# A second mixture's weight ring of 24 places instead of 12, with loads that wait for one gather

### What does this kernel compute?

```python
def _moe2_ref(x, expert_emb, tau, w1, w2):      # N, D, E, F = 1536, 512, 8, 1024
    ...
    expert_idx = np.argmax(logits, axis=1)
    ...
    for e in range(E):
        mask = expert_idx == e
        if not mask.any():
            continue
        h = np.maximum(x[mask] @ w1[e], 0.0)
        out[mask] = gate_w[mask, None] * (h @ w2[e])
    return out.astype(np.float32)
```

### What was edited?

The ring gets 24 places. The twelve further ones lie in a tensor of their own, `ring_b_more`, in memory that the first mixture used, and SyncE waits for all stores of the first mixture's result before it issues the steered slots' loads. A wait is put in so that the loads after the `w1` pieces of slot 2 (and, if slot 2 loads nothing, those of slot 3) are issued when slot 2's gather has landed; two waits that could not be reached with EARLY at 2 are taken out.

```diff
-    RING_B = 12
+    RING_B_FIRST = 12
...
+    RING_B = 24 if near else RING_B_FIRST
...
-        ring_b = sb("ring_b", [P, RING_B, PIECE], F32, second)
+        ring_b = sb("ring_b", [P, RING_B_FIRST, PIECE], F32, second)
...
         sent_gate = sb("sent_gate", [P, 3, G, SLOTS], BF16, second)
+        if near:
+            ring_b_more = sb("ring_b_more", [P, RING_B - RING_B_FIRST, PIECE], F32, second)
...
         def ring_b_piece(s, k):
-            slot = ring_b[:, (s * WP + k) % RING_B, :]
+            at = (s * WP + k) % RING_B
+            slot = ring_b[:, at, :] if at < RING_B_FIRST else ring_b_more[:, at - RING_B_FIRST, :]
...
             once.wait_ge(steered, 1)
+            for g in range(G):
+                once.wait_ge(stored[g], 16)
             sp_slots(eng, once, EARLY)
...
                 for k in range(WP):
                     n = s * WP + k
-                    if n == 0:
-                        for g in range(G):
-                            inside.wait_ge(stored[g], 16)
-                    if n == W1P:
-                        inside.wait_ge(gather[0], 16)
+                    if (s, k) in ((EARLY, W1P), (EARLY + 1, 0)):
+                        inside.wait_ge(gather[EARLY % 2], 16 * (EARLY // 2 + 1))
                     if n >= RING_B:
                         ps, pk = divmod(n - RING_B, WP)
                         inside.wait_ge(w1b_lo if pk < W1P else w2b_lo, half_nth(ps, pk))
```

### Where does the old version spend its time?

The page is one execution under the profiler, slowest core; times in us unless marked ns, Lnnn a source line. Parts: engine busy times, 40 slices in busy tenths (PEclk is TensorE's granted clock), DMA queues, the critical chain, the costliest instruction groups (busy, mean ns, idle before and its releaser), DMA issues. The chain is left out here.

```text
span 883.5 us, 12977 instructions
## 1 busy us (share of the span) xinstructions
PE 843.8 (96%) x4635; PEld 751.3 (85%) x4635; DVE 484.0 (55%) x943; ACT 424.4 (48%) x805; POOL 212.3 (24%) x260
## 2 busy tenths in 40 slices
PE   5699999999999999999999999999999899989996
PEld 4589999898989989898999989899898678767884
DVE  2775675652357465235757423654456765678452
ACT  4675664642445464334636323243354455566451
POOL 7775522411142241114322000100000211101210
PEclk9799999999999999999999999999999999999999
DMA  4631453431144253114334220464410655897250
GB/s 164 192 131 62 145 176 120 155 117 51 60 132 148 103 188 107 52 44 147 115 121 136 83 72 13 144 211 159 178 36 25 238 215 187 308 335 265 85 183 25
DMA packets 50140, 119.93 MB, mean 136 GB/s; under 512 B 5047, under 2 KB 5063, under 8 KB 50064
## 3 DMA queue, kind: packets, MB, share of 16 engines
q1 hardware_dynamic: 45760, 108.44, 35.4%
q0 software_dynamic: 2576, 7.39, 2.4%
q10 hardware_dynamic: 1728, 3.15, 0.9%
HBM read 112.67 MB, written 7.08 MB: 136 GB/s over the span
## 5 line engine op out<-in xcount | busy, mean ns | idle before, releaser
L1534 PE MATMUL bank<-xTh,w1h 128*128 128x384 f32 (+2 forms) x544 | 181.7, 334 | 5.3 <-DVE xTl L1276 5.3
L1536 PE MATMUL bank<-xTh,w1l 128*128 128x384 f32 (+2 forms) x544 | 179.9, 331 | 0.0
L1535 PE MATMUL bank<-xTl,w1h 128*128 128x384 f32 (+2 forms) x544 | 179.8, 331 | 0.0
L1534 PE MATMUL bank<-w2h,hTh 128*128 128x512 f32 x384 | 153.9, 401 | 0.0
L1000 ACT ACTIVATE hTh<-bank 128x384 fp32r<-128x384 f32 (+2 forms) x136 | 64.4, 473 | 181.3 <-PE bank L1536 181.1
L1536 PE MATMUL bank<-w2h,hTl 128*128 128x512 f32 x384 | 150.7, 392 | 0.0
L1535 PE MATMUL bank<-w2l,hTh 128*128 128x512 f32 x384 | 150.0, 391 | 0.0
L1290 DVE SCALAR_TENSOR_TENSOR hTl<-bank,hTh 128x384 fp32r<-128x384 f32 (+2 forms) x136 | 72.3, 532 | 112.1 <-ACT hTh L1000 111.5
L1534 PEld LDWEIGHTS bank<-xTh,w1h 128*128 128x128 f32 x544 | 103.6, 190 | 6.5 <-DVE xTl L1276 5.9
L1535 PEld LDWEIGHTS bank<-xTl,w1h 128*128 128x128 f32 x544 | 103.6, 190 | 0.6
L1536 PEld LDWEIGHTS bank<-xTh,w1l 128*128 128x128 f32 x544 | 103.5, 190 | 0.0
(11 more groups left out here) (220 smaller groups left out, 1494.2 us busy)
## 6 DMA issues: line engine op xcount, KB each, us to landing
ring_a<-w1a SPq DMA_DIRECT2D x52, 512.0 KB, 3.6
ring_a<-w2a SPq DMA_DIRECT2D x52, 512.0 KB, 4.4
ring_b<-w1b SPq DMA_DIRECT2D x36, 512.0 KB, 5.8
ring_b<-w2b SPq DMA_DIRECT2D x36, 512.0 KB, 8.8
raw_qk<-qk SPq DMA_DIRECT2D x48, 256.0 KB, 3.2
raw_v<-v SPq DMA_DIRECT2D x12, 256.0 KB, 2.7
x<-acc ACTq DMA_DIRECT2D x12, 256.0 KB, 2.0
raw_vs<-vsinks SPq DMA_DIRECT2D x2, 192.0 KB, 3.0
```

The source lines that it names most:

```text
L1534: eng.matmul(o, ah, bh, start=start, stop=False)
L1535: eng.matmul(o, ah, bl, start=False, stop=False)
L1536: return eng.matmul(o, al, bh, start=False, stop=stop)
```

### What were the times without the change?

| What | Value |
|---|---|
| Time, median of three runs | 882.33 us |
| The profiled execution's own time | 885.26 us |
| Its span | 883.5 us |
| TensorE matmul busy over the span | 843.8 us (96%) |
| VectorE busy, ScalarE busy | 484.0 us (55%), 424.4 us (48%) |
| ring_b loads over the span, 512 KB each | 36 of w1b, 36 of w2b |
| ring_b loads issued from 686.2 us on | 32 of w1b, 32 of w2b |
| TensorE's wait for the first gather of a steered slot (window 686 to 704 us) | 1.4 us, once |
| ScalarE's waits for w1b pieces to land (window 660 to 884 us) | 21.7 us, 21 times |

### What was predicted before the run?

It took loads to bound consecutive expert-changing slots of the second mixture, and TensorE slots without loads. 882.3 - 8.5 - 0.5 - 0.5 = 872.8, with 1 us taken off the gain: 873.8 us, range 870.0 to 878.5 in 8 cases of 10.

### Did it help?

The edit saved 1.6% of the run time.

The changed kernel took 868.96 us (median of four runs, 868.02 to 872.25) against 883.39 us before, where a fourth run of 889.61 us has joined the three whose median was 882.33 us: a ratio of 0.9844 with a 95% interval of 0.9813 to 0.9875. That is faster, and by more than the range forecast: its lower end was 870.0 us.

A forecast was written before the change was run, and what follows sets the result against it.

The forecast's parts named there:

- The main cause: Second mixture, consecutive expert-changing slots: a place comes free only when the slot one and a half before has been split.
- the two paces: Second mixture: 15.4 us a slot where consecutive slots load new experts, 12.3 us where nothing is loaded and TensorE sets the pace.
- The middle of the part: Consecutive expert-changing slots of the second mixture: three slots take about 37.8 us instead of 46.3, 8.5 us less.
- The estimate of 12.6 us for a slot: Expert-changing slot: VectorE's cycle of 12.0 us without idle, plus something like 0.6 us for ScalarE's first rounding.
- Ahead of and behind that stretch: Edges of the stretch of consecutive expert-changing slots: perhaps another 0.5 us goes.
- a chain between the engines: A hidden chain between ScalarE, VectorE and TensorE may hold some gain back; 1 us taken off the gain.
- The first gather: Waiting loads leave the first gather more bandwidth; TensorE waited 1.4 us for it, of which 0.5 us was counted as gain.
- the quiet stretch ahead of the burst: Stretch before 740 us, where few loads ran: with 24 places it can take the next slots' pieces in.
- The feared way to a slower kernel: Some 20 loads at once, 10 MB, crowd later gathers; TensorE waits for rows, ending near 885 us; slower given 0.04.

### Why was the prediction too cautious?

**The main cause, which the prediction named.** Slots that change their expert waited for their own `w1` weights, because a place came free too late. With 12 places a `w1` load was issued 3.4 to 4.8 us before the first of its pieces was rounded, the time that the piece took to land; with 24 it is issued 22.6 to 25.7 us ahead. The time from the first slot's scatter to the last one's went from 175.01 to 163.51 us, 11.5 us less, and ScalarE's 21.7 us of waits for `w1` pieces went to none. With the 24 places alone, without the wait for the gather, the same stretch took 163.55 us; with that wait alone and 12 places it took 173.79 us.

**What was right.** Faster, and through this wait; and the two paces that the forecast set against each other, some 15.4 us for a slot with loads (15.0 us measured between scatters) and 12.3 us for one paced by TensorE.

**What failed: the size, in three terms, all too small.**

- The middle of the part was to gain 8.5 us: "Three slots then take about 37.8 us". The estimate of 12.6 us for a slot added 0.6 us for ScalarE's first rounding to VectorE's work. VectorE's timeline shows an idle of 0.40 us there, within TensorE's pace: the slots took 12.28 us. Over the burst, the four slots in a row that change their expert, scatter to scatter, 9.5 us went (58.62 to 49.11 us).
- Ahead of and behind that stretch "perhaps another 0.5 us" was to go, and 1 us was taken off the whole for a chain between the engines that might come to light. From the first scatter to the burst 3.5 us went (50.10 to 46.61 us): isolated changes of expert there had lost time too, with ScalarE idle for 2.0 to 2.5 us before a rounding. Behind the burst 1.5 us came back (66.29 to 67.79 us): the scatter that a slot's wait had held back was followed more closely by the next (9.83 us before, 11.47 after). That leaves 2.0 us, and no hidden chain showed, with the slots at TensorE's 12.28 us. This is the larger miss: the terms of both points came to 8.5 + 0.5 - 1.0 = 8.0 us, and 11.5 us were measured.
- The first gather: "TensorE waited 1.4 us for it, of which I count 0.5". With the wait that lets it go first, steering to first scatter went from 16.54 to 14.90 us, with 12 places and with 24: 1.6 us. All of TensorE's wait went, not a third: the gathers of the first three steered slots landed after 6.5 us in the median before, and after 3.5 us with 12 places and the later loads held back.

The measured terms, 11.5 + 1.6 = 13.1 us, taken from the 882.33 us known beforehand give 869.2 us; 868.96 us was measured.

**What was right for a wrong reason.** The forecast said that the quiet stretch ahead of the burst "can take the next slots' pieces in". It did: 16.2 MB went over there against 10.1 MB before. But the gain does not need that much: with 16 places 12.1 MB went over there and the kernel took 869.07 us, and the burst itself moved 356 GB/s. What was missing was a load's lead over its use, not bandwidth.

**The feared way to a slower kernel did not come.** The fear was that gathers, crowded by loads in flight, would land late and TensorE wait for rows. Over the steered part a gather landed after 5.2 us in the median and 8.5 at most before, 5.4 and 7.7 after. TensorE waited for none after the change, since a gather is asked for about a slot ahead.

The Trainium skill, "Perfetto Trace Analysis", section "Optimization Strategy", says that the same gap repeating on the engine that should be saturated can mean that there is not enough memory for the next tile to be allocated, and names the buffer count. The trace agrees: TensorE's matmuls waited for `w1l` in 10 bouts of 1.4 us at most, and with 16 places instead of 12 none of these waits is left.

The Trainium skill, "DMA: Bandwidth & Descriptors", section "Issuing engines are not separate DMA queues", says that transfers started by different engines run on the same 16 DMA engines and interleave. The gathers agree with it: issued by GpSimd, those of the first three steered slots took 6.5 us in the median beside SyncE's loads in the kernel before, and 3.5 us with the same 12 places when the later loads were held back.

**What is, as far as shown, no work of the change.** The two profiled executions differ by 17.2 us, more than the medians (14.4), because the one of before reached the steering 4.1 us later. The kernel with the wait for the gather alone reached it at 682.12 us with the same work ahead of it. From the steering to the last scatter, the traces show 13.1 us less than before for the changed kernel, 11.9 for the 24 places alone, 2.9 for the wait alone and 13.1 for 16 places; the medians show 14.4, 11.7, 2.7 and 13.7. So the medians hold little or nothing of the 4.1 us. What the traces show of where those 4.1 us went is TensorE's clock, in the next section but one.

### What carries over to other kernels?

Read a ring by the lead it gives each kind of piece: which earlier piece holds its place, when that is released, and whether issue to use then covers issue to landing; a mean of transferred bytes does not show it. Here four places more (12 to 16, 869.07 us) were as good as twelve (868.96 us). When a resource is freed, expect the stretch to fall to the pace of the next engine, 12.28 us here, and take that pace from slots where it already rules rather than adding margins for chains that no row shows.

### What did the runs show of the hardware that was not expected?

TensorE's granted clock fell once in the short waits for weights, and not in each slot that had them. Of the kernel before (window, its length; TensorE, its weight loads, VectorE, ScalarE, GpSimd busy; granted clock, DMA share, GB/s):

```profile
776.00:780.00 4.00, 2.02 (x8) 1.00 (x7) 3.76 (x4) 3.52 (x6) 0.00 (x0) 1.00 1.04 400
...
792.00:796.00 4.00, 3.14 (x8) 1.88 (x9) 3.88 (x5) 3.76 (x6) 0.00 (x0) 0.77 1.04 396
796.00:800.00 4.00, 4.00 (x16) 3.15 (x16) 4.00 (x5) 3.00 (x5) 2.04 (x2) 0.80 0.51 178
```

With TensorE busy for 2.02 of 4 us from 776 to 780 us the grant stayed at 1.00. One slot later, with 3.19 of 4 us from 788 to 792 us and 3.14 in the next 4, it was 0.77 and then 0.80 of full speed, a mix of its two levels of 1.2 and 2.4 GHz: 4 x 0.23 + 4 x 0.20 = 1.7 us of full-speed time, on top of the waits. With the wait for the gather alone and 12 places it fell in the same way (0.94 and 0.63 from 784 to 792 us); with 16 and 24 places it stayed at 1.00 there. The share of busy time hides this: TensorE counts as busy for 4.00 of 4 us in the last row, but with 16 matmuls where the same stretch at 1.00 has some 20.

The other fall lies far ahead of the change, in the first 60 us. The kernel before was granted 0.65 from 30 to 40 us and 0.67 from 40 to 50 us, the kernel after 0.66 and then 1.00: some 3 us of the 4.1 by which the profiled executions differ up to the steering. TensorE had been busy for 4.4 of 10 us from 30 to 40 us in the first, 5.9 in the second. With the 24 places alone it was busy for 4.6 of 10 us, and the grant was 0.69 and then 0.97; with the wait alone and with 16 places it was 0.66 and 1.00. So the longer fall stands in the one trace of the kernel before only. That the medians hold little of the 4.1 us speaks for a difference between executions and not between kernels; one trace of each kernel does not show it, and why the fall comes was not tried.
